# Where a first pair of tiles is turned, and how the softmax and weight casts ahead of it are cut

## The edit

There are four parts, all in what comes before or within pair 0.

1. Softmax of tiles 0 and 1. Before, each had its own load, maximum, exponential and normalisation; now one pass covers both, as for the later pairs. The one load of both comes first in the queue.
2. A VectorE memset of one column and an exponential over it (`spark`) are put at the head of ScalarE's program, ahead of ScalarE's share of the loads of x.
3. The casts of `w1` to its high part are six of 1024 columns instead of two of 1024 and two of 2048. In the first unit, TensorE makes the terms of gate and value that read a_hi, then those that read a_lo, then those that read a_rem.
4. In pair 0, the second half of a turn moves from right after the first half to a place between the gate product and the value product of the tile's last unit. ScalarE and VectorE split that half ahead of `hidden_hi` and `hidden` of the last unit.

The number of convolution steps in each unit of the first tile changes as well.

```diff
+            act.wait_ge(spark_set, 1)
+            act.activation(spark[:], spark[:], ACT.Exp)
             act.wait_ge(halo_zero, 1)
             for b in range(2, P // PER_BATCH):
                 halo_of_batch(act, 0, b)
...
-            exp(1)
             for s in range(2):
                 sigmoid(s, s)
                 hidden_hi(s, s)
-                if s == 0:
-                    w1_parts_hi(2)
+                w1_parts_hi(2 + s)
...
+                    if first and k % FC == FC - 1:
+                        a_parts_hi((k + 1) // (2 * FC), (k + 1) // FC % 2, 1)
...
-                    if first and k == 4:
-                        w1_parts_hi(3)
-                    for half in range(2):
+                    if first and k in (3, 5):
+                        w1_parts_hi(4 + (k - 3) // 2)
+                    for half in range(1 if first else 2):
...
             w1_parts_lo(0)
             for half in range(2):
                 a_parts_lo(0, 0, half)
-            maximum(1)
-            less(1)
             w1_parts_lo(1)
...
-                        per = [0, 1, 2, 1, 2, 1, 1, 2, 1, 3]
+                        per = [1, 1, 2, 1, 2, 1, 1, 2, 1, 2]
...
-                if first and (i, j) == (0, 0):
-                    for step in range(SMAX):
-                        yield "tile 1", step
...
+                        if first and j == FC - 1:
+                            a_parts_lo((k + 1) // (2 * FC), (k + 1) // FC % 2, 1)
                         hidden(s, k)
...
+            def first_up():
+
+                pe.wait_ge(a_hi_done, 1)
+                for g in range(2):
+                    up_half(0, 0, 0, g, range(2))
+                pe.wait_ge(a_lo_done, 1)
+                for g in range(2):
+                    up_half(0, 0, 0, g, range(2, 3))
+                pe.wait_ge(a_lo_done, APARTS)
+                for g in range(2):
+                    up_half(0, 0, 0, g, range(3, 5))
...
-            up(0, 0, 0)
+            first_up()
             up(1, 0, 1)
...
-                        up(2 * FC * pair + ahead, (ahead // FC) % 2, ahead)
-                    for half in range(2):
+                        up_half(2 * FC * pair + ahead, (ahead // FC) % 2, ahead, 0)
+                        if first and ahead == FC - 1:
+                            turn(0, 1, 1)
+                        if first and ahead == 2 * FC - 1:
+                            turn(1, 0, 1)
+                        up_half(2 * FC * pair + ahead, (ahead // FC) % 2, ahead, 1)
+                    for half in range(1 if first else 2):
```

More of the change, by code:

```diff
@@ L78, in dynamic_conv_glu_kernel @@
         w2_parts = sb("w2_parts", [P, FC, 2, D], F32R)
+        spark = sb("spark", [P, 1], F32)
         top = sb("top", [P, 2 * TI, H], F32)
@@ L115, in dynamic_conv_glu_kernel @@
         x_loaded = [sem(f"x_loaded{i}") for i in range(2)]
-        gen_first = [sem(f"gen_first{i}") for i in range(2)]
         gen_loaded = sem("gen_loaded")
@@ L120, in dynamic_conv_glu_kernel @@
         halo_zero = sem("halo_zero")
+        spark_set = sem("spark_set")
         ident_set = sem("ident_set")
@@ L160, in turn_at, with over_taps @@
         def turn_at(pair, half):
[L162 to L172, removed]
+            return (TURN_FIRST if isinstance(pair, int) and pair == 0 else TURN) + half
+        def over_taps(v):
+            return v.unsqueeze(3).to_broadcast([P, 2 * TI, H, K])
         STEPS = [("x", 0, 0), ("x", 1, 0), ("x", 2, 0)]
@@ L236, in load_w1 @@
                                      w[P:D, cols]).then_inc(w1_loaded[c], 16)
[L238 to L241, removed]
             def load_gen(pair):
-                sp.wait_ge(less_top, pair + 1)
+                wait(sp, less_top, pair)
                 sp.dma_start(gen[:].rearrange("p s h k -> p (s h k)"),
                              g_rows[:, bass.ds(2 * TI * H * K * pair, 2 * TI * H * K)]).then_inc(gen_loaded, 16)
-            first_gen(0)
+            load_gen(0)
             first_x(0)
@@ L253, in _ @@
                 halo_of_batch(sp, 0, b)
-            first_gen(1)
             load_w1(0)
@@ L304, in _, with exp @@
         def _(act):
-            def exp(r):
-                act.wait_ge(less_top, r + 1)
-                act.activation(expo[:, tokens(r)], expo[:, tokens(r)], ACT.Exp).then_inc(exp_done, 1)
+            def exp(pair):
+                act.wait_ge(less_top, pair + 1)
+                act.activation(expo[:], expo[:], ACT.Exp).then_inc(exp_done, 1)
             def a_parts_hi(pair, i, half):
@@ L341, in copy_y, with w1_parts_hi @@
                          y_ps[:, 2 * half:2 * half + 2, 0:2 * D]).then_inc(y_copied, 1)
-            def w1_parts_hi(c):
-                cols = slice(GROUPS[c][0] * P, GROUPS[c][1] * P)
-                act.wait_ge(w1_loaded[c], 96)
+            def w1_parts_hi(q):
+                cols = slice(2 * q * P, (2 * q + 2) * P)
+                act.wait_ge(w1_loaded[[low <= 2 * q < past for low, past in GROUPS].index(True)], 96)
                 act.copy(w1_hi[:, :, :, cols], w1_raw[:, :, :, cols]).then_inc(w1_hi_done, 1)
+            act.wait_ge(spark_set, 1)
+            act.activation(spark[:], spark[:], ACT.Exp)
             act.wait_ge(halo_zero, 1)
@@ L374, in tiles @@
                         sigmoid(s, k)
+                    if first and k % FC == FC - 1:
+                        a_parts_hi((k + 1) // (2 * FC), (k + 1) // FC % 2, 1)
                     if k == (EXP_AT_FIRST if first else EXP_AT) and not last:
-                        exp(pair + 2)
+                        exp(pair + 1)
                     if k % FC == 1:
@@ L397, in _ @@
         def _(dve):
[L398 to L412, removed]
@@ L414, in softmax, with maximum, less @@
-            def softmax(r, step):
-                n = SMAX * r
+            def maximum(pair):
+                dve.wait_ge(gen_loaded, 16 * (pair + 1))
+                wait(dve, less_top, pair)
+                dve.tensor_reduce(top[:], gen[:], AX_X, ALU.max).then_inc(top_done, 1)
+            def less(pair):
+                dve.wait_ge(top_done, pair + 1)
+                wait(dve, smax_step, SMAX * pair)
+                dve.tensor_tensor(expo[:], gen[:], over_taps(top[:]), ALU.subtract).then_inc(less_top, 1)
@@ L417, in softmax @@
+            def softmax(pair, step):
+                n = SMAX * pair
                 if step == 0:
-                    dve.wait_ge(exp_done, r + 1)
+                    dve.wait_ge(exp_done, pair + 1)
                     wait(dve, smax_step, n)
-                    dve.tensor_reduce(total[:, tokens(r)], expo[:, tokens(r)], AX_X, ALU.add).then_inc(smax_step, 1)
+                    dve.tensor_reduce(total[:], expo[:], AX_X, ALU.add).then_inc(smax_step, 1)
                 elif step == 1:
                     dve.wait_ge(smax_step, n + 1)
-                    dve.tensor_scalar_add(total[:, tokens(r)], total[:, tokens(r)], EPS).then_inc(smax_step, 1)
+                    dve.tensor_scalar_add(total[:], total[:], EPS).then_inc(smax_step, 1)
@@ L424, in softmax @@
                 elif step == 2:
                     dve.wait_ge(smax_step, n + 2)
-                    dve.reciprocal(share[:, tokens(r)], total[:, tokens(r)]).then_inc(smax_step, 1)
+                    dve.reciprocal(share[:], total[:]).then_inc(smax_step, 1)
                 else:
                     dve.wait_ge(smax_step, n + 3)
-                    wait(dve, conv_step, 0 if isinstance(r, int) and r < 2 else 2 * CONV * (r - 1))
-                    dve.tensor_tensor(taps[:, tokens(r)], expo[:, tokens(r)], over_taps(share[:, tokens(r)], r),
-                                      ALU.mult).then_inc(smax_step, 1)
+                    wait(dve, conv_step, 2 * CONV * pair)
@@ L433, in conv @@
+                    dve.tensor_tensor(taps[:], expo[:], over_taps(share[:]), ALU.mult).then_inc(smax_step, 1)
             def conv(pair, i, n):
@@ L437, in conv @@
                     dve.wait_ge(x_loaded[i], FIRST_X + 16 * pair)
-                    dve.wait_ge(smax_step, SMAX * (i + 1 if isinstance(pair, int) and pair == 0 else pair + 2))
+                    dve.wait_ge(smax_step, SMAX * (pair + 1))
                     wait(dve, turned, 4 * pair + 2 * i)
@@ L471, in hidden_lo @@
                                   ALU.subtract).then_inc(h_lo_done, 1)
+            dve.memset(spark[:], 0.0).then_inc(spark_set, 1)
             for t in range(2):
@@ L478, in w1_parts_lo @@
                 cols = slice(2 * q * P, (2 * q + 2) * P)
-                dve.wait_ge(w1_hi_done, 1 + [low <= 2 * q < past for low, past in GROUPS].index(True))
+                dve.wait_ge(w1_hi_done, q + 1)
                 dve.tensor_tensor(w1_lo[:, :, :, cols], w1_raw[:, :, :, cols], w1_hi[:, :, :, cols].bitcast(F32),
@@ L547, in tiles @@
                         s = 2 * FC * pair + k
+                        first = isinstance(pair, int) and pair == 0
+                        if first and j == FC - 1:
```

(29 more changed lines are left out.)

## The program it belongs to

```python
w = softmax(weight_gen)                    # 4 x 4096 x 8 heads x 7 taps
x_unf = x_pad[:, idx, :]                   # the 7 last tokens of each token, D = 192
a = einsum('bshk,bskhg->bshg', w, x_unf)   # 16384 tokens x 192
gate = sigmoid(a @ w_gate); val = a @ w_val   # 192 -> 1536
out = (gate * val) @ w_out                 # 1536 -> 192
```

## The kernel as it stood

| what | before |
|---|---|
| time, median of 3 (lowest to highest) | 1378.84 us (1378.7 to 1381.56) |
| the profiled execution: its time, its span | 1378.28 us, 1376.5 us |
| TensorE matmul busy | 1351.8 us, 98% of the span |
| VectorE busy, ScalarE busy | 1004.5 us (73%), 603.0 us (44%) |
| TensorE on the chain that ended last | 97% of it |
| mean granted TensorE clock | 0.999 of full speed |
| weight loads of TensorE in the first of 40 slices | 3 tenths busy, then 8 |

### Its profile

The page is one execution under the profiler, slowest core; times in us unless marked ns, Lnnn a source line. Parts: engine busy times, 40 slices in busy tenths (PEclk is TensorE's granted clock), DMA queues, the critical chain, the costliest instruction groups (busy, mean ns, idle before and its releaser), DMA issues.

```text
span 1376.5 us, 19798 instructions
## 1 busy us (share of the span) xinstructions
PE 1351.8 (98%) x7120; PEld 1178.8 (86%) x7120; DVE 1004.5 (73%) x1457; ACT 603.0 (44%) x982; POOL 0.7 (0%) x6
## 2 busy tenths in 40 slices
PE   5999999999999999999999999999999999999998
PEld 3888888888888888888888888888888888888887
DVE  8876767777777777767777677776777777687753
ACT  4444444444443444535345443444444445344443
POOL 0000000000000000000000000000000000000000
PEclk9999999999999999999999999999999999999999
DMA  7001102011020100102010020110201102010000
GB/s 224 14 35 48 40 0 75 11 47 40 0 75 11 58 28 31 44 11 75 11 43 32 11 75 11 47 40 0 75 11 47 40 5 70 11 68 12 12 0 24
DMA packets 16185, 52.25 MB, mean 38 GB/s; under 512 B 1840, under 2 KB 6956, under 8 KB 16168
## 3 DMA queue, kind: packets, MB, share of 16 engines
q1 hardware_dynamic: 16070, 51.72, 10.9%
q10 hardware_dynamic: 98, 0.30, 0.1%
HBM read 39.43 MB, written 12.58 MB: 38 GB/s over the span
## 4 chain that ended last, share of the span: by engine, by line
PE 97%; DVE 1%; ACT 1%; DMA 0%; issue 0%; ACTq 0%; DVEq 0%
PE up_ps L630 64%; PE y_ps L642 21%; PE y_ps L645 10%; PE turn_ps L607 1%; PE turn_ps L610 1%; DVE tap_x L199 0%; DVE acc L204 0%; DMA x_in<-in_x_dram 0%; DVE hid L466 0%; DVE a_lo L450 0%; ACT h_hi L330 0%; ACT w_hi L346 0%; ACT sig L325 0%; ACT y_parts L340 0%; PE y_ps L653 0%
## 5 line engine op out<-in xcount | busy, mean ns | idle before, releaser
L466 DVE TENSOR_TENSOR hid<-up_ps,sig 128x512 f32<-128x512 f32 x384 | 265.6, 692 | 287.4 <-PE up_ps L630 124.9
L642 PE MATMUL y_ps<-w_parts,h_hi 128*128 128x384 f32 x1536 | 461.4, 356 | 0.0
L330 ACT CAST h_hi<-hid 128x512 fp32r<-128x512 f32 x384 | 238.9, 622 | 445.0 <-DVE hid L466 445.0
L645 PE MATMUL y_ps<-w_parts,h_lo 128*128 128x192 f32 x1536 | 385.1, 251 | 0.0
L325 ACT ACTIVATE sig<-up_ps 128x512 f32<-128x512 f32 x384 | 230.1, 599 | 269.7 <-PE up_ps L630 269.5
L470 DVE TENSOR_TENSOR h_lo<-hid,h_hi 128x512 fp32r<-128x512 f32 x384 | 264.4, 689 | 70.5 <-ACT h_hi L330 67.8
L630 PE MATMUL up_ps<-a_hi,w_hi 128*128 128x512 f32 x768 | 310.1, 404 | 1.8 <-ACT sig L325 1.3
L645 PEld LDWEIGHTS y_ps<-w_parts,h_lo 128*128 128x128 f32 x1536 | 292.4, 190 | 13.9
L630 PE MATMUL up_ps<-a_rem,w_hi 128*128 128x512 f32 x768 | 303.6, 395 | 0.4 <-DVE a_rem L457 0.4
L630 PE MATMUL up_ps<-a_hi,w_lo 128*128 128x512 f32 x768 | 302.0, 393 | 0.0
L630 PE MATMUL up_ps<-a_lo,w_hi 128*128 128x512 f32 x768 | 301.6, 393 | 0.0
(11 more groups left out here) (38 smaller groups left out, 345.6 us busy)
## 6 DMA issues: line engine op xcount, KB each, us to landing
x_in<-in_x_dram SPq DMA_DIRECT2D x30, 960.0 KB
out_dram<-y SPq DMA_DIRECT2D x31, 384.0 KB, 2.4
gen<-in_weight_gen_dram SPq DMA_DIRECT2D x15, 224.0 KB, 2.5
w_raw<-in_moe_w_out_dram SPq DMA_DIRECT2D x1, 1152.0 KB, 6.4
w_raw<-in_moe_w_gate_dram SPq DMA_DIRECT2D x6, 128.0 KB, 6.4
w_raw<-in_moe_w_val_dram SPq DMA_DIRECT2D x6, 128.0 KB, 6.7
x_in<-in_x_dram SPq DMA_DIRECT2D x1, 768.0 KB
w_raw<-in_moe_w_gate_dram SPq DMA_DIRECT2D x2, 256.0 KB, 6.6
```

The lines of the kernel that those rows point to most:

```text
L330: act.copy(h_hi[k % HB][:], hid[k % 2][:]).then_inc(h_hi_done, 1)
L466: dve.tensor_tensor(hid[k % 2][:], val_ps(k)[:], sig[k % 2][:], ALU.mult).then_inc(hid_done, 1)
L642: pe.matmul(y_ps[:, b, 0:2 * D], h_hi[k % HB][:, cols], w2_parts[:, j].rearrange("p a d -> p (a d)"), start=(j == 0), stop=False, skip_gro ...
L645: mm = pe.matmul(y_ps[:, b, 0:D], h_lo[k % HB][:, cols], w2_parts[:, j, 0], start=False, stop=(j == FC - 1), skip_group_check=True)
```

## A guess before measuring

TensorE was taken to bound the kernel nearly everywhere. 1378.8 - 4.5 (turns) + 0.2 (new wait) - 2.4 (start) + 0.5 (later convolution) = 1372.6 us, between 1369.5 and 1376.

## Measured

Run time stayed within half a per cent, up by 0.18%.

The changed kernel took 1382.26 us (median of 15 executions, 1381.91 to 1382.61), against 1379.84 us (median of 15, 1378.25 to 1381.73) for the kernel before. The ratio is 1.0018, with a 95% interval of 1.001 to 1.0026: it became slower, by a little, where 1372.6 us had been forecast.

The account below looks back on a forecast made before the run.

Parts of the forecast that it names:

- The steady state is unchanged: Everything behind pair 0: the claim that the change alters nothing there, so it got no term in the sum.
- The turns: Pair 0's two turns: a down and a gate product cover the waits, 4.5 us gained, less 0.2 us new wait behind.
- The first unit, the table load and the smaller casts: Start, first up to first down product: operand order, earlier sigmoid table load and smaller casts regain 2.4 of 2.8 us idle.
- The early exponential ahead of ScalarE's loads of x: Kernel start: its table load delays the x transfers, so the convolution and the whole start come about 0.5 us later.
- The sum: Whole kernel: 1378.8 - 4.5 + 0.2 - 2.4 + 0.5 = 1372.6 us.
- The strongest way to no gain: First tile: queued x transfers start the convolution 3 us late, nearly full VectorE makes TensorE wait 4 us, giving 1379 us.

## Looking back

### Why the prediction was wrong

The main cause: the change declares a one-column tensor (`spark`) in the middle of the on-chip memory, which moves the operands behind it by 32 bytes, and TensorE, which sets the pace of the whole kernel (busy for 99% of it), then needs 3.472 us in the place of 3.447 for a unit, its ten up matmuls and eight down matmuls for 128 of the 1536 columns. There are 384 such units, and the unit right behind each turn loses more, 3.41 against 3.47 to 3.48 us. Together that costs 11 us, more than the 7 us that the change gains in pair 0, the first two tiles. It is shown from both sides: with that declaration moved behind all others, the changed kernel took 1371.32 us in the place of 1382.26; with nothing but an unused column at that place, the kernel before took 1391.35 us in the place of 1379.84. With a_hi, a_lo and a_rem, the operands that stream through the up products, at those 32 bytes and what lies behind them at 64, the time was 1382.35 us; with all of it at 64 it was 1370.55 us. So those three carry the loss. Why 32 bytes slow them is not shown.

The step that failed is the sentence "The steady state is unchanged", by which all that lies behind pair 0 took no term in the sum. TensorE's instructions are indeed the same there; the addresses of their operands are not. From the first product of the third tile to the end the kernel took 1276.0 us in the place of 1266.0, a term of 10 us that the sum put at nothing. The Trainium skill, SBUF — State Buffer, section "Operand start alignment", says that an operand must start at a multiple of its element size, that this is about legality and not speed, and that its runs timed nothing; the runs here add that a legal move of 32 bytes is worth 0.8% of this kernel. The same page's section "Specifications (TRN2)" gives lines of 16 bytes, and 32 bytes are two whole ones; by that row alone no difference would be expected, and the measurement decides.

The rest of the forecast, point by point:

- The turns (each tile's convolution is transposed by TensorE in two halves ahead of its units). Forecast: 4.8 us of waits for the first half's split, nearly all covered by a down product and a gate product, 4.5 us gained, with 0.2 us of new wait behind. Measured: 0.3 us of wait is left, none was added behind the turn, and the last two units of a tile with the turn between them went from 10.19 us (first tile) and 10.18 us (second) to 7.93 and 7.94 us in the changed kernel with its column declared last, 4.5 us together. With the turns put back in that kernel, the profiled span grew by 4.8 us. Right. What no term had: with the turns at the old place, many executions also lose time at a lower granted clock, up to some 4 us, and with the new place none does (last section).
- The first unit, the table load and the smaller casts. Forecast: 2.4 us of the 2.8 us that TensorE idles between the first up product and the first down product. Measured: 9.68 us became 7.24, a gain of 2.44 us. Right.
- The early exponential ahead of ScalarE's loads of x. Forecast: the convolution starts 0.5 us later. Measured: 0.13 us (7.55 to 7.68), and the first up product 0.33 us later (20.78 to 21.11). The table load ran from 0.75 to 2.03 us, while ScalarE waited for the memset that its loads of x need; the first issue went from 2.11 to 2.14. The term was too large: the table load was over before the loads of x could start in any case. The Trainium skill, ScalarE: Activation LUTs, section "What ACT_TABLE_LOAD costs", gives about 1283 ns; the trace's 1.28 us agrees.
- The sum. Its terms make 6.2 us. Up to the first product of the third tile, the first behind the part that was changed, the changed kernel is 6.05 us ahead, and 6.9 us with its column declared last. Behind that point it loses 10 us. In the profiled executions that makes 1380.5 against 1376.5 us of span; the medians lie 2.4 us apart because the profiled execution of the kernel before, 1378.28 us, is among its fastest. For the same reason the kernel with the column declared last gains 8.5 us by the medians (1379.84 to 1371.32) and 7.0 by the profiled spans: 1.5 us of the 8.5 come from the longer executions of the kernel before, which no term held.
- The strongest way to no gain that the prediction named, late transfers and a full VectorE in the first tile, did not come about: the convolution started 0.13 us late and not 3, and VectorE had finished the next convolution at 55.3 us, before the turn at 56.09 us that needs it.

### What to carry to other kernels

In these programs a new tensor moved all that are declared behind it. Where TensorE is busy all the time, declare small new tensors last, or compare the operands' addresses in both programs before calling the steady state unchanged; and when a result contradicts the waits, compare the period of the steady unit in both traces first. An unused column put into the old kernel tells an effect of addresses from one of the code in a single run. The placing is itself worth trying: among the kernels here that differ in nothing else, the time ran from 1367.0 to 1382.4 us.

### What the runs showed of the hardware that was not expected

The time between the starts of consecutive matmuls of the up products repeats from unit to unit within 1 ns in most tiles, and its pattern goes with the addresses, not with the code. The ten medians in the fifth unit of an even tile, in ns, gate and value (the last one runs to the next down product), by the place of the operands:

```
before                 253 229 233 236 224 | 231 236 228 232 231
after, column last     253 229 233 236 224 | 231 236 228 232 231
after                  250 235 233 234 231 | 235 233 234 231 227
before, unused column  250 235 233 234 231 | 235 233 234 231 227
column ahead of h_hi   252 233 231 227 227 | 227 227 227 227 235
```

The kernels before and after with the operands at the old place share a row, and so do both with them 32 bytes further. The addresses do not settle it alone, though: in the changed kernel tile 5 keeps 3.467 us in each of its nine units without a turn and tile 7, on the same addresses, 3.480 us. So something that went before a tile counts too, but for 0.013 us only, and both values are slower than the 3.447 us of the old place. With the column ahead of h_hi, which of TensorE's operands moves h_hi and h_lo alone, those of the down products, there are six spacings of 227 ns in the up products, where the others have up to 236. So the weight loads and matmuls of a whole unit are coupled, and where the operands start limits which of several stable rhythms they keep. By what route (the reads of the moving operand, the loads of the next weights, or both against each other) no run here shows, and multiples of 64 bytes are not the whole rule: moving all by 64 gave 3.440 us in the place of 3.447, and h off by 32 was the fastest of all.

The kernels with the turns of pair 0 at the old place spread widely between executions (1378.25 to 1381.73 us before, 1375.98 to 1380.71 us with the turns put back), those with the new place hardly (1381.91 to 1382.61 us after, 1371.16 to 1371.63 us with the column last). The mean granted clock of each execution goes with it. Of 19 executions of the kernel before that ran beside the last experiments:

| mean granted clock | executions | time, us |
|---|---|---|
| 0.999 | 8 | 1378.38 to 1379.28 |
| 0.998 | 5 | 1379.92 to 1380.60 |
| 0.997 | 5 | 1381.53 to 1382.51 |
| 0.996 | 1 | 1383.10 |

With the turns put back in the changed kernel it is 0.999 at 1375.98 to 1376.33 us, 0.998 at 1377.66 and 1377.68 us, and 0.995 to 0.997 at 1378.93 to 1380.71 us. In all 37 executions of the kernels with the turns at the new place it is 0.999 or 1.000. An estimate: a stretch at half clock costs half its length and lowers the mean by half its share, so that a mean lower by 0.003 over 1380 us stands for 4.1 us, the size of the spread. The one profile in which the clock falls ahead of the last matmul is that of the kernel before with an unused column, whose mean was 0.998: TensorE had waited 2.5 us within the first turn, made the second half of the turn at 61.95 us, and 0.7 us later the clock went from 1.00 to 0.50 for 3.4 us, in which ten up matmuls took 3.33 us in the place of 2.35. The profiled execution of the kernel before has the same wait without the fall. So the waits that the change fills cost more than their length in some executions, and putting the turns back moved the median by 6.35 us where the profiled span moved by 4.8. What decides whether the clock falls, no run here shows, and in the long executions of the kernel before itself the place of the fall was not seen.
